# Loads of w_out issued one slot later, behind that slot's loads of q and k

**Profile.** One profiled execution on the slowest core, in us unless ns is written; L12 is line 12 of the kernel. 1 busy time (PEld: TensorE's weight loads), 2 busy tenths in 40 slices (PEclk: granted clock), 3 DMA queues, 4 the chain that ended last, 5 costly groups with the idle time before them and its releaser, 6 DMA issues.

```text
span 436.3 us, 6051 instructions
## 1 busy us (share of the span) xinstructions
PE 425.2 (97%) x2148; PEld 317.6 (73%) x2148; DVE 289.5 (66%) x479; ACT 254.5 (58%) x291; POOL 185.0 (42%) x210
## 2 busy tenths in 40 slices
PE   8999999878999999999999999999999999999997
PEld 4333366565768768769697786976977878889997
DVE  6788899999866758548586575765675750664430
ACT  5999897847677658366474646756566521122221
POOL 3087746878763563562535608356080003220000
PEclk9999999999999999999999999999999999999999
DMA  7756432364432330322312313123210001001011
GB/s 226 193 163 206 138 127 59 96 178 146 135 92 74 113 113 13 101 84 75 99 34 81 104 57 95 55 81 104 63 42 18 18 20 38 0 0 38 18 38 54
DMA packets 25902, 36.97 MB, mean 85 GB/s; under 512 B 4368, under 2 KB 24080, under 8 KB 25872
## 3 DMA queue, kind: packets, MB, share of 16 engines
q1 hardware_dynamic: 25728, 36.59, 28.0%
q10 hardware_dynamic: 144, 0.00, 0.0%
HBM read 31.07 MB, written 5.51 MB: 84 GB/s over the span
## 4 chain that ended last, share of the span: by engine, by line
PE 85%; DVE 11%; issue 2%; ACT 1%; DMA 1%; SPq 0%; DVEq 0%; ACTq 0%
PE pv_ps L742 14%; PE out_ps L818 8%; PE h_ps L782 7%; PE out_ps L820 7%; PE out_ps L819 7%; PE h_ps L784 7%; PE h_ps L783 7%; PE s_ps L730 5%; PE s_ps L731 5%; PE s_ps L727 4%; DVE tile_sum L554 4%; PE s_ps L794 3%; DVE wout_lo L607 2%; PE pv_ps L820 1%; PE pv_ps L819 1%
## 5 line engine op out<-in xcount | busy, mean ns | idle before, releaser
L451 ACT ACTIVATE p<-s_ps,cap_sb 112x896 f32<-112x896 f32 x96 | 96.3, 1003 | 74.5 <-PE s_ps L731 66.6
L554 DVE TRANSPOSE_TENSOR_REDUCE tile_sum<-p 128x28 f32<-128x896 f32 x96 | 105.7, 1104 | 31.8 <-ACT p L457 31.5
L457 ACT ACTIVATE p<-p,cap_sb 112x896 f32<-112x896 f32 x96 | 109.1, 1137 | 3.0
L742 PE MATMUL pv_ps<-p,v 112*64 112x448 f32 x384 | 77.5, 545 | 0.0
L818 PE MATMUL out_ps<-wout_hi,lnt_lo 128*128 128x384 f32 x168 | 58.7, 350 | 0.9 <-DVE wout_lo L607 0.9
L820 PE MATMUL out_ps<-wout_hi,lnt_hi 128*128 128x384 f32 x168 | 57.3, 341 | 0.0
L819 PE MATMUL out_ps<-wout_lo,lnt_hi 128*128 128x384 f32 x168 | 57.3, 341 | 0.0
L742 PEld LDWEIGHTS pv_ps<-p,v 112*64 112x64 f32 x384 | 25.4, 136 | 42.8 <-issue 42.5
L730 PE MATMUL s_ps<-q_mix,k_lo 128*112 128x448 f32 x144 | 53.6, 372 | 2.6 <-POOL q_mix L363 2.4
L782 PE MATMUL h_ps<-win_hi,x_lo 128*128 128x512 f32 x132 | 54.8, 415 | 0.5 <-POOL x_lo L396 0.5
L731 PE MATMUL s_ps<-q_mix,k_hi 128*112 128x448 f32 x144 | 52.6, 365 | 0.0
(11 more groups left out here) (116 smaller groups left out, 671.6 us busy)
## 6 DMA issues: line engine op xcount, KB each, us to landing
q_raw<-qT SPq DMA_DIRECT2D x72, 112.0 KB, 2.6
k_raw<-kT SPq DMA_DIRECT2D x72, 112.0 KB, 2.7
v<-vP SPq DMA_DIRECT2D x48, 112.0 KB, 2.3
out<-out_rows SPq DMA_DIRECT2D x28, 192.0 KB, 1.9
solu<-w_in SPq DMA_DIRECT2D x6, 512.0 KB, 3.6
out_rows<-w_out SPq DMA_DIRECT2D x4, 384.0 KB, 3.2
wout_odd<-w_out SPq DMA_DIRECT2D x4, 384.0 KB, 3.6
x_ring<-qT SPq DMA_DIRECT2D x6, 224.0 KB, 3.3
```

Source lines behind the costliest of these rows:

```text
L451: act.activation(p[group % PROBS][0:QT, :, :], score_bank(group)[0:QT, :, 0:S], ACT.Tanh, scale=cap_sb[0:QT, 3:4]).then_inc(tanh_done, 1)
L457: act.activation(rows, rows, ACT.Exp, bias=cap_sb[0:QT, 4:5], scale=cap_sb[0:QT, 1:2]).then_inc(exp_done, 1)
L554: dve.tensor_reduce(tile_sum[:, g, :], p[group % PROBS][:, :, :].rearrange("p e (b j) -> p (e b) j", j=32), AX.X, ALU.add, apply_transpose ...
L742: last = pe.matmul(pv_ps[e * D:(e + 1) * D, 0:S], v[n % 2][:, e, g, :], probs[0:QT, e, :], start=(g == 0), stop=(g == NQ - 1))
```

**Timings so far.**

- median of 3 runs: 438.25 us (438.18 to 438.49)
- the profiled execution: 438.09 us, of it span 436.3 us
- TensorE (PE) busy: 425.2 us, 97%
- VectorE (DVE) busy: 289.5 us, 66%
- ScalarE (ACT) busy: 254.5 us, 58%
- GpSimd (POOL) busy: 185.0 us, 42%
- chain that ended last: PE 85%, DVE 11%, issue 2%

**Computes.**

```python
scores = cap * tanh(q @ k.T / sqrt(64) / cap)
attn = softmax(scores)                      # over the keys
x = (attn @ v), heads side by side          # 1792 x 768
h = x @ w_in                                # 768 x 1024
solu = h * softmax(h)
ln = (solu - mean) / sqrt(var + 1e-06) * g_ln
out = ln @ w_out                            # 1024 x 768
```

**Patch.** In slots 21, 25, 28, 29, 31 and 33 the queue got the loads of chunks 2 to 7, behind the loads of q, k and v of that slot. Now it gets each of them in the slot after (22, 26, 29, 30, 32, 34). Loads of q and k stand in slots 29, 31, 33 and 35, of v in 22, 26, 30 and 34. So chunk 4 now stands behind the first half of q and k of pair 9, and chunks 2, 3, 5 and 7 stand behind a load of v.

```diff
                 if slot == 12:
                     load_wout(0)
                     load_wout(1)
-                if slot in WOUT_SLOT[:-2]:
-                    load_wout(WOUT_SLOT.index(slot) + 2)
+                if slot - 1 in WOUT_SLOT[:-2]:
+                    load_wout(WOUT_SLOT.index(slot - 1) + 2)
```

**Effect.** Change in run time: +0.19%.

The changed kernel takes 439.22 us (median of 22 executions, 438.10 to 440.22) against 438.24 us before (22 executions, 437.74 to 438.85). The ratio is 1.0019, 95% interval 1.0011 to 1.0026: slower by about 0.2%.

A forecast was written before the change was run, and what follows sets the result against it. VectorE was taken to bound the stretch from 73 to 108 us, so TensorE's 1 us gain returns as waiting: 438.25 - 1 + 1, no change. The forecast was 438.0 us, 436.9 to 438.9 in 8 of 10 cases.

The forecast's parts named there:

- It shortens TensorE's one wait for a split q by roughly 1 us.: About 60 to 110 us into the span: q and k loaded earlier cut TensorE's 2.4 us wait by roughly 1 us.
- VectorE bounds this stretch, and its durations can move by up to 0.6 us each.: From 73 to 108 us VectorE runs back to back; shifted GpSimd work changes a few instructions by up to 0.6 us.
- TensorE's 1 us turns into a longer wait at 108.88, and what follows starts at the same time.: At the first output tile's last chunk, TensorE waits 1 us longer for VectorE's wout_lo, so the time doesn't change.
- The sum: Whole kernel: 438.25 - 1 + 1, the gain at the split q lost again at 108.88, gives no change.
- The rival of 439.5 us: Earlier GpSimd work lengthens two or three more VectorE instructions: 438.25 + 2 x 0.6 = 439.5 us; slower had chance 0.13.

**Why the prediction was wrong.**

It forecast 438.0 us (436.9 to 438.9) with no change as the likeliest; the measured median is 439.22, outside the range by 0.3 us, and slower by 0.2%. Half of the executions (438.10 to 438.91) fell in the range or within 0.01 us of it; the other half (439.53 to 440.22, called long below) is what it had no term for.

**The main cause, as far as the traces show it.** Half of the executions take 1.4 us longer because TensorE runs slot 37 late or at half its clock, behind idle time that the changed order has moved there. Before, TensorE stood 2.38 us ahead of the scores of slot 36; its clock then ran near half (0.57 from 96 to 100 us), on work that had slack, and it stood 0.22 us ahead of slot 37. After, slot 36 begins a little earlier, while ScalarE's release of slot 37 comes no earlier (99.57 against 99.40 us), so a second gap of 1.85 us opens there. Four of the five long executions that were traced have the low clock from about 100 us on, on slot 37's scores and the product with v behind them, where there is little slack; none of the six short ones (the kernel before among them) has it there. The clearest are two in which GpSimd was made to wait for VectorE, so that VectorE was on time (it began to split the last chunk of w_out at 107.94 and 108.19 us, against 108.11 in a short execution of the change). In the first of them the granted clock was 0.57 from 100 to 104 us instead of 1.00, 16 matmuls took 4.91 us instead of 3.23, and the span was 437.9 us instead of 436.5. In these two VectorE's delay isn't what made them long.

In the long execution of the unaltered change that was traced (440.18 us), two things add up: slot 38 starts 2.12 us late, 0.60 of it because VectorE was late and held ScalarE up, 1.52 on the matmuls between slots 37 and 38 at the low clock.

**Which loads do it.** With every chunk but chunk 4 moved, 6 of 10 executions were long (439.13 us and more) and the others took 437.70 to 438.12; with chunk 4 alone moved, 2 of 10 were long; of the kernel before, 3 of 64. So the loads that now let v pass, after which the second half of the next q and k follows chunk 5 at once, are enough to bring the long executions. Whether chunk 4 brings any, 2 of 10 are too few to tell. Chunk 4 brings the second, smaller loss: the early q and k put GpSimd's k_lo in front of VectorE's split of chunk 3, 1.65 us instead of 1.03; with chunk 4 alone moved the last split starts 0.67 us later and the main group is about 0.5 us slower. In the whole change part of this is given back: the last split starts 0.25 us later, and the short executions are 0.2 us slower.

**"It shortens TensorE's one wait for a split q by roughly 1 us."** Mis-sized: 2.38 to 2.11 us, 0.3. The loads it waits for stand behind chunk 5, that chunk waits for the very split that the collision lengthened, and its load left 0.63 us later (86.03 against 85.40 us), so the loads of q and k behind it left only 0.31 us earlier. With chunk 4 left in its place the gain was 0.76 us (2.38 to 1.62).

**"VectorE bounds this stretch, and its durations can move by up to 0.6 us each."** Right for the short executions, in mechanism and size: 1.03 to 1.65 us at one place, 1.57 to 0.97 at another, and TensorE waits 1.18 us for the last split instead of 0.94. The size is too small for the little instructions: one of 0.19 us took 1.00 in a long execution.

**"TensorE's 1 us turns into a longer wait at 108.88, and what follows starts at the same time."** This step failed. It took TensorE's idle time as free, and the time of its matmuls as fixed. In the short executions it nearly held (0.2 us). In the long ones that were traced with VectorE on time, the product with v behind slot 37's scores took 1.68 us longer at the low clock; that used up the wait ahead of the last chunk and made ScalarE late, and the execution ended 1.4 us later (a span of 437.9 us against 436.5). The sum had no term for the clock.

**The rival of 439.5 us** was that two or three more VectorE instructions are lengthened, 1.2 us in all. It came near the measured time, and its mechanism is half there: in the traced long execution of the unaltered change, VectorE's last split started 1.24 us later than before (109.10 against 107.86 us), chiefly by two instructions (1.65 instead of 1.03 us, 1.00 instead of 0.19). An estimate of what that lateness makes is 439.3 us: 438.32 of the short execution and the 1.0 us by which its last split is later than there (where VectorE was made to wait and came 1.48 us late, an execution took 1.52 us more). The measured time was 440.18. And in the two long executions above VectorE was not late.

**What stays open.** Whether the low clock makes all the long executions isn't shown, and one experiment speaks against it: with TensorE kept busy by filler work in its gaps the mean clock stayed at 1.0 (0.999 in one execution), and still 4 of 10 were 1.4 us longer. In all other runs of the change and its variants, each of the 46 long executions has a mean clock of 0.996 or less, while 16 of the 45 short ones have 0.999 or 1.0; but 29 of the short ones have 0.996 too, and a mean doesn't say where the low stretch fell. A late VectorE can do it without the clock: with VectorE made to wait near 95 us, an execution of 439.84 us had the last split 1.48 us late and a clock of 1.00 from 100 to 104 us. In the two traces of the unaltered change VectorE began its split of chunk 5, near 95.2 us, 0.07 us ahead of GpSimd's rounding (short) and 0.07 us behind it (long), so such an order may well add to a long execution. Yet forcing that order and a second one in VectorE's favour left 6 of 8 executions long. How the long executions divide between the two causes isn't settled, nor why the clock falls behind the first gap in one execution, behind the second in another, and behind neither in a third.

**What to carry to other kernels.**

Before an engine's idle gap is written down as slack, ask where the gap goes when its releaser comes earlier, and which work TensorE will be doing right behind it: here a gap of 1.82 us was followed by matmuls that took 1.68 us longer. On a stretch that VectorE bounds, earlier GpSimd work is no free gift, because it lands beside other VectorE instructions; one wait that took a collision away made two others, and the kernel with it took 441.67 us against 439.61 without. And look at all the times, not at a median: one profile shows one of two groups that lie 1.4 us apart.

**What the runs showed of the hardware.**

TensorE's granted clock fell to half for some 3 to 7 us inside a kernel whose TensorE is 97% busy, behind gaps of 1.8 to 3.1 us, and in some executions of the same kernel and not in others (means of 0.999 and 0.996 among the executions of one program). The 16 matmuls of the product with v behind slot 37's scores took 3.23 us at full clock and 4.91 with the clock at half for most of them. The Trainium skill, "TensorE: Matmul & The Clock Gate", section "HAM oscillation — how this bites in real kernels", says that waits between pieces of work can throttle TensorE anew each time; the traces agree in part, with a mean granted clock of 0.57 from 100 to 104 us behind gaps of 2.08 and 1.82 us in one execution, and of 1.00 behind gaps of 2.11 and 1.85 us in another. A VectorE instruction of 128x28 elements took 1.00 us instead of 0.19, and one of 128x14 1.09 instead of 0.24, beside GpSimd's work: the smallest ones lose the most for their size.
